# Attention: products with v moved to other steps of the next head, and another order of GpSimd's splits

**Profiler page.** How to read it: one execution, slowest core, us unless ns; L and a number is a source line. 1 busy time by engine, 2 the same in 40 slices (tenths; PEclk the granted TensorE clock), 3 DMA queues, 4 the chain that set the end, 5 groups by cost and what they waited for, 6 DMA issues and landing times.

```text
span 829.3 us, 14809 instructions
## 1 busy us (share of the span) xinstructions
PE 797.5 (96%) x4652; PEld 733.5 (88%) x4652; DVE 535.4 (65%) x1224; ACT 372.5 (45%) x853; POOL 290.4 (35%) x304
## 2 busy tenths in 40 slices
PE   6898999999899999999999999999999999999998
PEld 4777878787799999999999999999998888888886
DVE  6788888888879853443443344344446888888872
ACT  6788888888811211111111111111115566666643
POOL 5888889899765310010010002000455311111100
PEclk9999999999999999999999999999999999999999
DMA  6756656565354210010010021000130333333341
GB/s 174 172 136 169 160 163 175 151 164 146 104 165 143 72 29 1 1 39 1 1 39 1 1 37 28 0 1 1 39 140 29 124 115 136 137 127 134 127 140 51
DMA packets 63852, 74.06 MB, mean 89 GB/s; under 512 B 25856, under 2 KB 46976, under 8 KB 63808
## 3 DMA queue, kind: packets, MB, share of 16 engines
q1 hardware_dynamic: 63808, 73.48, 30.9%
HBM read 59.61 MB, written 13.84 MB: 89 GB/s over the span
## 4 chain that ended last, share of the span: by engine, by line
PE 88%; DVE 4%; issue 3%; POOL 2%; DMA 1%; SPq 1%; ACT 1%; DVEq 1%; POOLq 0%
PE bank L1144 23%; PE bank L1200 16%; PE bank L1241 11%; PE bank L1263 8%; PE bank L1204 8%; PE bank L1126 7%; PE bank L1103 5%; PE bank L1266 4%; PE bank L1090 3%; PE bank L1086 3%; DVE ptl L882 2%; PE bank L1089 1%; POOL w2outl L635 1%; DMA dec<-cum_scratch 1%; DMA ident<-in_ident_in 0%
## 5 line engine op out<-in xcount | busy, mean ns | idle before, releaser
L731 ACT ACTIVATE slope_h<-bank 128x384 f32<-128x384 f32 x96 | 47.2, 492 | 316.7 <-PE bank L1144 276.8
L966 DVE TENSOR_TENSOR g<-bank,slope_h 128x384 f32<-128x384 f32 x96 | 53.4, 556 | 188.5 <-ACT slope_h L731 188.5
L1200 PE MATMUL bank<-gh,wouth 128*128 128x384 f32 x384 | 128.5, 335 | 0.4 <-DVE xT L978 0.3
L1144 PE MATMUL bank<-xh,winh 128*128 128x384 f32 x384 | 128.5, 335 | 0.0
L1200 PE MATMUL bank<-gh,woutl 128*128 128x384 f32 x384 | 128.3, 334 | 0.0
L1144 PE MATMUL bank<-xl,winh 128*128 128x384 f32 x384 | 128.3, 334 | 0.0
L1144 PE MATMUL bank<-xh,winl 128*128 128x384 f32 x384 | 128.3, 334 | 0.0
L673 ACT ACTIVATE sc<-sc,negmax 128x128 f32<-128x128 f32 (+4 forms) x160 | 95.8, 599 | 18.1 <-DVE negmax L876 18.0
L882 DVE TENSOR_TENSOR ptl<-bank,pth 128x128 fp32r<-128x128 f32 (+4 forms) x160 | 78.0, 488 | 29.5 <-ACT pth L682 28.8
L564 POOL TENSOR_TENSOR xT<-xT,xl 128x384 f32<-128x384 f32 x20 | 21.7, 1114 | 209.4 <-DMA xl<-rinv_scratch 209.4
L876 DVE CUSTOM_DVE_ANT_0 sc<-bank,dec 128x128 f32<-128x128 f32 (+4 forms) x160 | 85.6, 535 | 6.2 <-PE bank L1090 3.4
(11 more groups left out here) (111 smaller groups left out, 1709.1 us busy)
## 6 DMA issues: line engine op xcount, KB each, us to landing
qk_raw<-in_qkT SPq DMA_DIRECT2D x64, 288.0 KB, 4.1
dec<-cum_scratch SPq DMA_DIRECT2D x31, 288.0 KB, 3.5
y_scratch<-yq SPq DMA_DIRECT2D x17, 512.0 KB, 2.6
yT<-y_scratch SPq DMA_DIRECT2D x68, 128.0 KB, 2.6
win_raw<-in_w_in SPq DMA_DIRECT2D x24, 256.0 KB, 2.9
wout_raw<-in_w_out SPq DMA_DIRECT2D x18, 256.0 KB, 2.6
out_x<-o_t SPq DMA_DIRECT2D x18, 256.0 KB, 2.9
v_raw<-in_v SPq DMA_DIRECT2D x32, 128.0 KB, 3.0
```

The source lines that it names most:

```text
L1144: last = mm(o, w[:, n, k, :], x[:, k, :], start=(m == 0), stop=(m == len(passes) - 1))
L1200: mm(bank[:, 4 + k, 0:CH], w[:, n, P * k:P * k + P], gh[n % 2][:], start=(n == 0 and w is wouth), stop=False)
```

**Old kernel.**

| | before |
|---|---|
| time, median of 3 runs | 831.84 us (831.67 to 831.89) |
| the profiled execution | 831.16 us, span 829.3 us |
| TensorE matmul busy | 797.5 us (96%) |
| VectorE busy | 535.4 us (65%) |
| ScalarE busy | 372.5 us (45%) |
| GpSimd busy | 290.4 us (35%) |
| waits of PE at L1126 (products with v) for VectorE's `ptl`, 20 to 240 us | 17.3 us |

**Task.**

```python
def _attn_ref(q, k, v, f):
    scale = 1.0 / np.sqrt(D)
    scores = scale * np.matmul(q, k.transpose(0, 1, 3, 2))
    cum = np.cumsum(np.log(np.clip(f, 0.0001, 1.0)), axis=-1)
    scores = np.where(causal, -1000000000.0, scores + cum[:, :, :, None] - cum[:, :, None, :])
    attn = np.exp(scores - np.max(scores, axis=-1, keepdims=True))
    attn = attn / (np.sum(attn, axis=-1, keepdims=True) + 1e-09)
    return np.matmul(attn, v)
```

**Change tried.** In steps counted from zero: the early half of a head leaves step 3 of the head itself and goes to step 1 of the next head, ahead of the turn. The late half leaves steps 1 and 2 of the next head and goes to its steps 3 (three blocks of keys) and 4 (two), ahead of the turns. `copy_low` and `combine` are moved to follow. GpSimd splits q and k of two heads on before the v of the current head, instead of after it.

```diff
@@ -582,13 +582,13 @@
             def pair(hp):
                 known = isinstance(hp, int)
                 for hh in range(2):
-                    split_v(hp, hh, known and hp == 0)
                     if known and hh == 1 and NORM_PAIR <= hp < NORM_PAIR + KD:
                         normalise_first(hp - NORM_PAIR)
                     if known and hh == 1 and SPLIT_PAIR <= hp < SPLIT_PAIR + KD:
                         split_first(hp - SPLIT_PAIR)
                     if not (known and hp == PAIRS - 1):
                         split_qk(hp + 1, hh, False)
+                    split_v(hp, hh, known and hp == 0)
 
 
             pool.wait_ge(qk_dma[0], 32)
@@ -699,13 +699,13 @@
             def pair(hp, first, last):
                 for k in range(STEPS):
                     upper(hp, k, first)
-                    if k == 0 and not first:
+                    if k == 1 and not first:
                         copy_low(hp - 1, 1, 0)
-                    if k == 3 and not first:
+                    if k == 4 and not first:
                         copy_low(hp - 1, 1, 1)
-                    if k == 5:
+                    if k == QB + 1:
                         copy_low(hp, 0, 0)
-                    if k == 8:
+                    if k == QB + 4:
                         copy_low(hp, 0, 1)
                     if k < STEPS - AHEAD:
                         exp(hp, k + AHEAD)
@@ -932,13 +932,13 @@
                         reciprocal(hp)
 
                     if k == 1 and not first:
+                        combine(hp - 1, 0, 1)
+                    if k == 2 and not first:
                         combine(hp - 1, 1, 0)
-                    if k == 4 and not first:
+                    if k == QB + 1 and not first:
                         combine(hp - 1, 1, 1)
-                    if k == 6:
+                    if k == QB + 2:
                         combine(hp, 0, 0)
-                    if k == 9:
-                        combine(hp, 0, 1)
                     lower(hp, k)
 
             dve.wait_ge(consts, 5)
@@ -948,6 +948,7 @@
             with dve.Fori(1, PAIRS - 1) as hp:
                 pair(hp, False, False)
             pair(PAIRS - 1, False, True)
+            combine(PAIRS - 1, 0, 1)
             combine(PAIRS - 1, 1, 0)
             combine(PAIRS - 1, 1, 1)
 
@@ -1104,8 +1105,9 @@
                                                sc[i][0:rows, P * j:P * j + P], ident[0:rows, 0:rows])
                 last.then_inc(turned, 1)
 
-            LATE_HALF = ((), (0, 1, 2), (3, 4), (), ())
-            EARLY_HALF = ((), (), (), (0, 1), ())
+            EARLY_KEYS = -(-PV_COLS[0][1] // P)
+            EARLY_STEP = 1
+            LATE_HALF = ((), (), (), (0, 1, 2), (3, 4))
             assert QB == 5
 
             def weigh(hp, hh, half, j):
@@ -1152,6 +1154,15 @@
                     elif not first:
                         weigh(hp - 1, 1, 1, j)
 
+            def early_half(hp, k, first):
+
+                if k % QB == EARLY_STEP:
+                    for j in range(EARLY_KEYS):
+                        if k >= QB:
+                            weigh(hp, 0, 0, j)
+                        elif not first:
+                            weigh(hp - 1, 1, 0, j)
+
             def pair(hp, first, last):
                 for k in range(STEPS):
                     if k < STEPS - AHEAD:
@@ -1160,11 +1171,9 @@
                         scores(hp + 1, k + AHEAD - STEPS)
                     if last and k == STEPS - 1:
                         hidden(0, 0, 0, True)
-                    if k % QB in (1, 2):
-                        late_half(hp, k, first)
+                    early_half(hp, k, first)
+                    late_half(hp, k, first)
                     turn(hp, k, first)
-                    for j in EARLY_HALF[k % QB]:
-                        weigh(hp, k // QB, 0, j)
 
             pe.wait_ge(pick_done, 1)
             pe.wait_ge(gate_step, 4)
@@ -1179,6 +1188,8 @@
             with pe.Fori(1, PAIRS - 1) as hp:
                 pair(hp, False, False)
             pair(PAIRS - 1, False, True)
+            for j in range(EARLY_KEYS):
+                weigh(PAIRS - 1, 1, 0, j)
             hidden(0, 0, 1, True)
             for j in range(QB):
                 weigh(PAIRS - 1, 1, 1, j)
```

**Outcome.** New time over old: 1.0985, so slower.

The changed kernel took 914.45 us (912.23 to 916.83, 4 runs) against 831.87 us: ratio 1.0985, 95% interval 1.0954 to 1.1017. It is 82.6 us slower. The forecast had been 818.5 us.

A forecast was written before the change was run, and what follows sets the result against it. TensorE was taken to set attention's pace, busy 36.48 of 40 us. Removing its wait saves at most 18.6 us, to 813 us; 5 us allowed for turns waiting for low parts gives 818.5 us, range 813.5 to 826.

The forecast's parts named there:

- The wait at the late half (the products with v of a head's last 320 queries), 0.58 us per head, goes: In attention, TensorE's wait for VectorE's low part before products with v would go: at most 32 x 0.58 = 18.6 us.
- About 13 of the 18.6 us of that wait stay as gain, 5 us being allowed for turns that wait for low parts: In steps one to three, turns would sometimes wait for low parts: 0.16 us per head, 5 us, taken off the 18.6.
- GpSimd's 5.66 us per head still fits, so its new order adds nothing to the sum: In attention, GpSimd's 5.66 us of work per head was claimed still to fit, beside TensorE's 6.08 us.
- TensorE's work stays the same: In attention, moving the products was claimed to leave TensorE's work unchanged, at 6.08 us per head.
- The strongest way to the other side is a stall of 0.7 us per head, 835 us: In attention, nearly full ScalarE and VectorE stall turns, or just-in-time keys delay scores: 0.7 us per head, about 835; slower: 0.07.

**Why the prediction was wrong.**

The main cause: GpSimd now splits v of a head after q and k of two heads on, and the DMA queue, which works in order, has the load of the next v waiting for that split, with the load of the decay row behind it. The decay row (the load that VectorE needs before it can add the decay to a head's scores) comes late for every second head, the one that had least time to spare (some 2 us), VectorE waits for it (48.0 us from 20 to 240 us, against 2.7 us, once, before), and TensorE waits for VectorE. With only GpSimd's order put back, the kernel took 828.32 us against 832.67; with the changed order kept and the decay row loaded ahead of v, 834.61 us. The changed kernel took 914.45.

- **The wait at the late half (the products with v of a head's last 320 queries), 0.58 us per head, goes**: right. In the kernel with the moved products alone, the wait of the products with v for VectorE's low part is gone, and 1.3 us of waiting for sums into xT is left between 20 and 220 us, where 16.7 us had stood for the low part.
- **About 13 of the 18.6 us of that wait stay as gain, 5 us being allowed for turns that wait for low parts**: too much. The moved products alone gained 4.4 us. The turns' waits for low parts were 3.4 us (20 to 220 us), within what was allowed. TensorE's idle time fell by 9.8 us (from 31.8 to 22.0 of the span), but its busy time rose by 6.5 us (804.0 against 797.5), a term that the sum put at nothing. In the steady stretch, 60 to 180 us, that kernel starts 864 products where 831 started before, 4.0% more, some 0.26 us of a head's 6.67. In the first 60 us it starts 319 against 323; its granted clock was 0.83 from 20 to 30 us, against 1.00 before. What makes up the rest of the longer busy time was not tested.
- **GpSimd's 5.66 us per head still fits, so its new order adds nothing to the sum**: the step that failed. GpSimd's busy time does fit (288.4 us against 290.4), and scores hardly waited for keys (1.5 us, once). But busy time says nothing of when a result in the middle of its list comes out, and who waits for it. The prediction names one reader of the reordered splits, the scores that need the keys. It does not follow the load that reuses v's raw buffer, and so not the decay row's load behind it: 48.0 us of waiting for that row, and 914.45 us, against 834.61 us with the decay row loaded ahead of v.
- **TensorE's work stays the same**: the 4652 products did, their duration did not. After idle stretches of 2.2 to 3.9 us before the late half the granted clock fell to its lower level, and busy time rose by 44.3 us, against 6.5 us with the moved products alone. How much of that was loss is bounded by the kernel whose idle stretches were filled with 300 products that nothing reads: 889.25 us. As work that is only added saves no time by itself, at least 25.2 of the 82.6 us came from the clock; the other 57.4 us are an upper bound for the wait itself, since that kernel's clock was still 0.83 from 20 to 60 us. That the rest of the 44.3 us of longer products was hidden behind the late decay row is likely, but was not shown.
- **The strongest way to the other side is a stall of 0.7 us per head, 835 us**: keys split just in time and stalled turns were named, not the decay row. The loss was 81.6 / 32 = 2.55 us per head. What set the pace was a loop (split, load, decay, products, scores, next split) that had become longer than two heads' work: 19.55 us in the stall looked at, where two heads had taken 13.3 us. GpSimd itself then waited 71.3 us for scores (20 to 240 us).

The Trainium skill, in DMA: Bandwidth & Descriptors, section "Anatomy of one DMA", which is written for loads that GpSimd issues, says that the DMA engines themselves wait on no semaphore: the sequencer that issues waits first. The trace, where SyncE issues, agrees: the queue's waits stand at the issuing line, 58.6 us at the load of v, and only 0.3 us at the load of the decay row behind it. In TensorE: Matmul & The Clock Gate, section "HAM oscillation", the Trainium skill describes a kernel whose products begin at the lower clock after every wait for a DMA. The trace agrees here too, with 0.51 granted after the 3.65 us stall, in which TensorE waited for VectorE and VectorE for the DMA.

**What to carry to other kernels.**

When work is reordered on one engine, follow each of its results to all its readers, the DMA issues that wait to reuse its input buffer among them, and then to whatever stands behind those issues in the same queue. In the trace that is the queue's own list of waits, and the time from a load's landing to its first use is the spare that a delay may eat: here it was some 2 us for one head and 3.5 us for the next, and the new order took more than the 2 us. A queue in order should have the load that is needed first, and waits least, at the front.

**What the runs showed that was not expected.**

Adding work made the kernel faster: 300 products with unread results, put where TensorE stood idle, cut 914.45 to 889.25 us, since the granted clock no longer fell so often (mean 0.99 against 0.94). And a stall of 3.65 us was followed by about 9 us at the lower clock, where products took longer. Of the 13 such stalls between 60 and 300 us, seven were followed by about 10 us at that level and six by 3 to 4 us; so such a wait cost TensorE more than the time for which it stood idle, at least those 25.2 us in all.
